# Routed experts in eight fixed passes of 256 rows, with the first layer turned round

**Profile.** One profiled execution on the slowest core, in us unless ns is written; L12 is line 12 of the kernel. 1 busy time (PEld: TensorE's weight loads), 2 busy tenths in 40 slices (PEclk: granted clock), 3 DMA queues, 4 the chain that ended last, 5 costly groups with the idle time before them and its releaser, 6 DMA issues.

```text
span 484.5 us, 8670 instructions
## 1 busy us (share of the span) xinstructions
PE 455.4 (94%) x2836; PEld 417.0 (86%) x2837; DVE 270.6 (56%) x535; ACT 176.9 (37%) x344; POOL 73.1 (15%) x112
## 2 busy tenths in 40 slices
PE   4899999999999999999999999879999999999994
PEld 3898889999999899999999998658888788887873
DVE  6978453664745632455655546546664747557221
ACT  2232253132331112443234421614574646547321
POOL 2023220020220002031312002201011011111111
PEclk9999899999999999999999988689999999999998
DMA  9999312308063009610420062235756383610110
GB/s 146 200 253 176 58 50 67 49 18 164 6 142 99 2 2 371 247 50 1 148 70 29 1 234 77 82 132 163 277 184 195 129 293 117 220 33 25 45 34 31
DMA packets 75200, 55.93 MB, mean 115 GB/s; under 512 B 52242, under 2 KB 70702, under 8 KB 75168
## 3 DMA queue, kind: packets, MB, share of 16 engines
q1 hardware_dynamic: 70992, 47.41, 36.9%
q0 software_dynamic: 1728, 4.73, 2.6%
q10 hardware_dynamic: 2448, 3.36, 2.4%
HBM read 48.99 MB, written 7.10 MB: 116 GB/s over the span
## 4 chain that ended last, share of the span: by engine, by line
PE 86%; DVE 6%; issue 3%; DMA 2%; ACT 1%; POOL 1%; SPq 0%; DVEq 0%; POOLq 0%
PE bank L1090 22%; PE bank L1092 20%; PE bank L1091 20%; PE bank L1322 3%; PE bank L1158 3%; PE bank L1107 2%; PE bank L1127 2%; PE bank L1143 2%; PE bank L1154 2%; DMA qb<-in_q 2%; PE bank L1245 2%; PE bank L1085 1%; PE bank L1202 1%; PE bank L1296 1%; DVE upto L853 1%
## 5 line engine op out<-in xcount | busy, mean ns | idle before, releaser
L709 ACT ACTIVATE hc_hi<-bank 128x384 fp32r<-128x384 f32 x48 | 23.5, 491 | 90.0 <-PE bank L1092 88.2
L912 DVE SCALAR_TENSOR_TENSOR hc_lo<-bank,hc_hi 128x384 fp32r<-128x384 f32 x48 | 26.6, 555 | 50.8 <-ACT hc_hi L709 50.5
L1090 PE MATMUL bank<-ut_hi,wc_hi 128*128 128x384 f32 x144 | 50.2, 348 | 1.0 <-DVE vt L921 1.0
L1036 DVE TENSOR_TENSOR expert_parts<-raw_expert,expert_parts x72 | 45.5, 685 | 8.0 <-ACT expert_parts L769 8.0
L1090 PE MATMUL bank<-hc_hi,wc_hi 128*128 128x384 f32 x144 | 49.1, 341 | 0.0
L1092 PE MATMUL bank<-ut_hi,wc_lo 128*128 128x384 f32 x144 | 48.8, 339 | 0.0
L1091 PE MATMUL bank<-ut_lo,wc_hi 128*128 128x384 f32 x144 | 48.8, 339 | 0.0
L769 ACT CAST expert_parts<-raw_expert x72 | 39.2, 616 | 25.8 <-PE bank L1092 17.8
L1092 PE MATMUL bank<-hc_hi,wc_lo 128*128 128x384 f32 x144 | 48.2, 335 | 0.0
L1091 PE MATMUL bank<-hc_lo,wc_hi 128*128 128x384 f32 x144 | 48.2, 335 | 0.0
L1090 PE MATMUL bank<-expert_parts,hT_hi 128*128 (+1 forms) x120 | 44.6, 372 | 0.0
(11 more groups left out here) (183 smaller groups left out, 967.8 us busy)
## 6 DMA issues: line engine op xcount, KB each, us to landing
raw_expert<-in_moe_w SPq DMA_DIRECT2D x16, 1536.0 KB, 7.0
route_sb<-in_moe_w_ch SPq DMA_DIRECT2D x10, 576.0 KB, 5.2
raw_late<-in_moe_w_ch SPq DMA_DIRECT2D x6, 576.0 KB, 4.6
xg<-sorted_rows ACTq DMA_DIRECT2D x17, 193.0 KB, 2.5
ab<-in_alpha SPq DMA_DIRECT2D x12, 192.0 KB, 5.5
kb<-in_k SPq DMA_DIRECT2D x12, 192.0 KB, 5.1
qb<-in_q SPq DMA_DIRECT2D x12, 192.0 KB, 5.0
vb<-in_v SPq DMA_DIRECT2D x12, 192.0 KB, 4.7
```

The source lines that it names most:

```text
L709: a.activation(hc[0][:, s[3], :], src[:, 0:TW], ACT.Relu).then_inc(mix_hi, 1)
L912: ins = d.scalar_tensor_tensor(lo, src, 0.0, hi.bitcast(F32), ALU.max, ALU.subtract)
L1036: ins = d.tensor_tensor(lo, whole, hi.bitcast(F32), ALU.subtract)
L1090: mm(dst, left[0], right[0], start=start, stop=False)
```

**Starting point.**

| | before |
|---|---|
| time, median of 3 runs | 481.6 us (481.46 to 483.92) |
| the profiled execution, its span | 484.5 us |
| PE busy | 455.4 us, 94% |
| DVE, ACT, POOL busy | 270.6, 176.9, 73.1 us |
| chain of waits | PE 86%, DVE 6%, issue 3%, DMA 2% |
| first rows loaded (issue) | 315.54 us |
| first product of the experts, end of the last | 319.9 us, 477.4 us |
| ACT starts to split the next expert at | 331.91, 352.35, 373.17, 393.97, 414.84, 435.64 us |
| ACT relu of each tile's first half at | 323.59, 333.70, 343.96, 354.15, 364.82, ... 469.34 us |

**Computes.**

```python
def _moe2_ref(x, w_gate, w_local, w1, w2):          # x (2, 768, 384), w1 (8, 384, 1024), w2 (8, 1024, 384)
    logits = np.einsum('bsd,de->bse', x, w_gate)
    local_gate = 1.0 / (1.0 + np.exp(-np.einsum('bsd,de->bse', x, w_local).squeeze(-1)))
    for b in range(B):
        prev_e = -1
        for s in range(S):
            fresh_e = int(np.argmax(logits[b, s]))
            if s == 0 or local_gate[b, s] < 0.5:
                e = fresh_e
            else:
                e = prev_e if prev_e >= 0 else fresh_e
            prev_e = e
            ls = logits[b, s] - logits[b, s].max()
            p = np.exp(ls)
            p /= p.sum() + 1e-09
            h = np.maximum(x[b, s] @ w1[e], 0.0)
            out[b, s] = p[e] * (h @ w2[e])
```

**Modification.** The tiles by plan become eight passes, one for each expert, each over the first 256 rows of that expert's region, in code with fixed addresses. Up to five more passes, for experts with more than 256 rows, are in conditional blocks that load and split the expert's weights again. In the first layer the weights w1 are held (128 x 128) and the turned rows (256 columns) stream, so the hidden values come out with the hidden index on the partitions, and the hidden transposes are gone; DVE takes the relu and the low part in one instruction. The rows that pad an expert's region are written as two blocks for each expert before the routed rows, not as one block behind its last row once the counts are known. The first rows are loaded from fixed addresses. The diff, cut to its core:

```diff
-        parts = take("expert_parts", 5 * EXPERT, F32R).rearrange("p (e n) -> p e n", e=5)
-        ODD = 3
-        at[0] = 7 * EXPERT
-
-        xg = [take(f"xg{i}", ROW) for i in range(2)]
-        y_out = [take(f"y_out{i}", D) for i in range(2)]
-        hh = [take(f"hh{i}", F // 2) for i in range(2)]
-        xT = [take(f"xT_{part}", D, F32R) for part in ("hi", "lo")]
-        hT = [[take(f"hT{i}_{part}", F // 2, F32R) for part in ("hi", "lo")] for i in range(2)]
+        parts = [[], []]
+        parts[0] = [take(f"expert_even_{part}", EXPERT, F32R) for part in ("hi", "lo")]
+        assert at[0] == 4 * EXPERT
+        hT = [take(f"hT_{part}", KF * PW, F32R).rearrange("p (m t) -> p m t", m=KF) for part in ("hi", "lo")]
+        xT = [take(f"xT_{part}", KD * PW, F32R).rearrange("p (k t) -> p k t", k=KD) for part in ("hi", "lo")]
+        assert at[0] <= 5 * EXPERT, at[0]
+        at[0] = 5 * EXPERT
+        parts[1] = [take(f"expert_odd_{part}", EXPERT, F32R) for part in ("hi", "lo")]
+        assert at[0] == 7 * EXPERT
+
+        xg = [[take(f"xg{i}{h}", ROW) for h in range(2)] for i in range(2)]
+        y_out = [take(f"y_out{h}", D) for h in range(2)]
...
+        def up_bank(q, g):
+            return bank[(q * KF // 2 + g) % 3]
+
+        def hT_pair(x, g):
+            return x[:, 2 * g:2 * g + 2, :]
+
+        def y_bank(q, h):
+            return bank[5 + (2 * q + h) % 3]
+
+        def xT_half(x, h):
+            return x[:, :, h * P:(h + 1) * P]
+
+        def turned_x(h):
+            return bank[3 + h][:, 0:D].rearrange("p (k t) -> p k t", k=KD)
...
+                    if n == NC:
+                        sp.wait_ge(consts, N_CONST)
+                        for e in range(E):
+                            for h in range(2):
+                                r = e * REGION + h * P
+                                sp.dma_start(sorted_rows[r:r + P, :], yrow[:]).then_inc(pads_out, 16)
...
+                    if ch == 0:
+                        pool.wait_ge(pads_out, 16 * 2 * E)
...
+            sp.wait_ge(plan_ok, 4)
+            for o in range(N_OVER):
+                q = E + o
+                e = sp.value_load(over_i[0:1, o:o + 1], min_val=0, max_val=E)
+                with sp.If(e < E):
+                    own = sp.value_load(own_i[0:1, o:o + 1], min_val=0, max_val=E - 1)
+                    sp.wait_ge(split_ok, q - 1)
...
+                    sp.wait_ge(yrow_ok, 2 * (q - 1))
+                    sp.wait_ge(meta_ok, 2 * (q - 1))
+                    row = sp.value_load(row_i[0:1, o:o + 1], min_val=0, max_val=(E - 1) * REGION + N_OVER * PW)
+                    for h in range(2):
+                        sp.dma_start(xg[q % 2][h], sorted_rows[bass.ds(row + h * P, P), :]).then_inc(xg_in[q % 2][h], 16)
+                    for h in range(2):
+                        sp.wait_ge(xg_in[q % 2][h], 16 * (q // 2 + 1))
...
+            load_rows(0)
+            load_rows(1)
+            for h in range(2):
+                transposed(0, h)
+
+            for q in range(E):
+                n = q + 1
+                for g in range(KF // 2):
+                    hidden(q, g)
+                    if g == 0 and 1 <= q < E - 1:
+                        act.wait_ge(yrow_ok, 2 * q)
+                        act.wait_ge(meta_ok, 2 * q)
+                        load_rows(n)
+                        act.wait_ge(w_in[n], 32)
+                        act.wait_ge(y2_ok, 2 * q)
+                    if 1 <= q < E - 1 and g < 3:
+                        split_hi(n, 2 * g)
+                        split_hi(n, 2 * g + 1)
+                if n < E:
+                    for h in range(2):
+                        transposed(n, h)
+                    if q:
+                        for c in range(6, N_SPLIT):
+                            split_hi(n, c)
...
+            def hidden(q, g):
+                dve.wait_ge(hhi_ok, q * KF // 2 + g + 1)
+                d.scalar_tensor_tensor(hT_pair(hT[1], g), up_bank(q, g)[:, :].rearrange("p (m t) -> p m t", m=2), 0.0,
+                                       hT_pair(hT[0], g).bitcast(F32), ALU.max, ALU.subtract).then_inc(hT_ok, 1)
+
+            def transposed(q, h):
+                dve.wait_ge(xhi_ok, 2 * q + h + 1)
+                d.tensor_tensor(xT_half(xT[1], h), turned_x(h), xT_half(xT[0], h).bitcast(F32),
+                                ALU.subtract).then_inc(xT_ok, 1)
+
+            def finish(q, h):
+                dve.wait_ge(y2_ok, 2 * q + h + 1)
+                if q:
+                    dve.wait_ge(scattered, (2 * q + h - 1) * 16)
+                d.tensor_scalar(y_out[h], y_bank(q, h)[:, 0:D], xg[q % 2][h][:, D:D + 1], None,
                                 ALU.mult).then_inc(yrow_ok, 1)
 
...
+            for c in range(0, 6):
+                split_piece(1, c)
+            for h in range(2):
+                transposed(0, h)
+            for q in range(E):
+                n = q + 1
+                for g in range(KF // 2):
+                    hidden(q, g)
+                    if n < E and g < 3:
+                        for c in (2 * g, 2 * g + 1):
+                            split_piece(n, c + (6 if n == 1 else 0))
+                if n < E:
+                    for h in range(2):
+                        transposed(n, h)
+                    if n > 1:
+                        for c in range(6, 10):
+                            split_piece(n, c)
+                finish(q, 0)
+                if 1 < n < E:
+                    for c in range(10, N_SPLIT):
+                        split_piece(n, c)
+                finish(q, 1)
...
-                for i in range(KD):
-                    last = up(0, i)
-                last.then_inc(s1_ok, 1)
-                up(1, 0)
-                turn(0)
-                for i in range(1, KD):
-                    last = up(1, i)
-                last.then_inc(s1_ok, 1)
-                x_transpose(1 - par, next_loads)
-                pe.wait_ge(hT_ok, t * 2 + 1)
-                if not (first or second):
-                    pe.wait_ge(yrow_ok, t - 1)
-                down(0)
-                turn(1)
-                for m in range(1, 4):
-                    down(m)
-                pe.wait_ge(hT_ok, t * 2 + 2)
-                for m in range(4, KF):
-                    last = down(m)
...
+            def x_transpose(q):
+
+                for h in range(2):
+                    pe.wait_ge(xg_in[q % 2][h], 16 * (q // 2 + 1))
+                    for i in range(KD):
+                        last = tr(bank[3 + h][:, i * P:(i + 1) * P], xg[q % 2][h][:, i * P:(i + 1) * P], ident[:])
+                    last.then_inc(x_T, 1)
+
+            def up(q):
+
+                hi, lo = parts[q % 2]
+                pe.wait_ge(xT_ok, 2 * q + 2)
+                pe.wait_ge(split_ok, q + 1)
+                for g in range(KF // 2):
+                    n = q * KF // 2 + g
+                    if n >= 3:
+                        pe.wait_ge(hT_ok, n - 2)
+                    for j in range(2):
+                        for i in range(KD):
+                            o = i * F + (2 * g + j) * P
+                            last = split_mm(up_bank(q, g)[:, j * PW:(j + 1) * PW], (hi[:, o:o + P], lo[:, o:o + P]),
+                                            [x[:, i, :] for x in xT], i == 0, i == KD - 1)
+                    last.then_inc(up_ok, 1)
+
+            def down(q, h):
+                hi, lo = parts[q % 2]
+                if 2 * q + h >= 3:
+                    pe.wait_ge(yrow_ok, 2 * q + h - 2)
+                for m in range(KF):
+                    cols = slice(KD * F + m * D, KD * F + (m + 1) * D)
+                    pe.wait_ge(hT_ok, q * KF // 2 + m // 2 + 1)
+                    last = split_mm(y_bank(q, h)[:, 0:D], [x[:, m, h * P:(h + 1) * P] for x in hT],
+                                    (hi[:, cols], lo[:, cols]), m == 0, m == KF - 1)
                 last.then_inc(y2_ok, 1)
-
...
             keep_busy(20)
             pe.wait_ge(plan_ok, 4)
...
+            pe.wait_ge(rows_ok, NCH)
+            for n in range(len(groups) - len(MIX), len(groups)):
+                wait_drained(pe, n)
+            x_transpose(0)
+            for q in range(E):
+                up(q)
+                if q + 1 < E:
+                    x_transpose(q + 1)
+                down(q, 0)
+                down(q, 1)
+            for o in range(N_OVER):
+                e = pe.value_load(over_i[0:1, o:o + 1], min_val=0, max_val=E)
+                with pe.If(e < E):
+                    x_transpose(E + o)
+                    up(E + o)
+                    down(E + o, 0)
+                    down(E + o, 1)
```

More of the change, by code:

```diff
@@ L50 @@
 NTOK = B * S
[L51 to L54, removed]
+PW = 2 * P
+N_OVER = (NTOK - 1) // PW
+REGION = NTOK + PW
 ROW = D + 2
@@ L321, in build @@
         sw = route_take(2)[0:E + 1]
-        tno = route_take(N_PLAN)[0:E + 1]
-        picks = route_take(2 * N_PLAN)[0:E + 1].rearrange("p (a t) -> p a t", a=2)
```

(172 more changed lines are left out.)

110 lines of the change are left out of this document (31 added, 79 removed).

**Outcome.** The kernel needs nearly the same time, 0.47% less.

Over 20 runs of each, the changed kernel took 481.2 us (median; 479.62 to 489.33) and the kernel before 482.95 us (480.94 to 488.13). Four of the changed kernel's executions fell in the chip's slower state and are left out of the ratio, which is 0.9953 with a 95% interval of 0.9930 to 0.9975: faster by about 2.3 us (the medians of all executions lie 1.75 apart), where 13 were forecast.

What follows compares the result with a forecast made beforehand. TensorE was taken to bound the kernel where the change acts: eight passes at 143 us plus 1.5 for half clock give 144.5 against 157.5, 13 less, with start and tail unchanged; 468.5 us predicted, range 463 to 477.

Steps and rivals of the forecast that it cites:

- a pass at 17.9 us: Expert passes: 8.35 us first layer, 8.3 second layer, about 0.7 row transposes, 0.5 seams; two tiles take 20.8 us.
- weight loads keep up at 0.11: First-layer products: 128-column products with new weights follow at 0.11 us, so loads barely keep up with 0.116 us products.
- row transposes and seams: Within each pass on TensorE: row transposes cost about 0.7 us and the seams 0.5.
- the hidden transposes at its 1.2 us a tile: Between the layers: sixteen hidden transposes per two tiles go, with the switches round them near 1.2 us a tile.
- The rival: First layer: weight loads or three banks waiting for DVE hold products to 0.17 us; adds 33, 501 in all; slower 0.08.
- no expert has over 256 rows: Expert passes: one expert has one tile, seven have two, none overflows, so eight passes run and conditional ones are skipped.
- the 11 and 13.5 reckoned: Work per pass: ACT some 11 us, DVE 13.5, both below 17.9, so splits and loads should stay hidden.
- Start and tail stay: Either side of the passes: first rows still wait for the last scatter; the end is one scatter and skipped branches.
- skipped branches: Tail: the unused conditional passes are skipped; the end is one scatter and these branches, with no time put on them.
- one more half: Start: after the last routed rows' scatter, one more half has to be turned before the first product, +0.5 us.

**Why the prediction was wrong.**

It was wrong on the time: 468.5 us was forecast, 13 less than before, with a range of 463 to 477, and 481.2 was measured, about 2.3 less than before. The direction was right, but a gain of 0.5% is one that the forecast would have called the same, with a chance of 0.04.

**The passes were right.** The forecast priced a pass at 17.9 us, from products that cost by their columns (0.116 us for 256) because weight loads keep up at 0.11. Measured were 0.12 us a product and 17.6 us a pass, with TensorE busy without a gap. That is partly two small errors that cancel: 72 products at 0.12 are 8.6 us and not 8.35, and row transposes and seams together were nearer 0.7 than 1.2. Of the 2.9 us by which the forecast's pass is shorter than two tiles, the hidden transposes at its 1.2 us a tile explain only 2.4. From first to last product it went from 157.5 to 142.6 us, 14.9 less; 13 were forecast. The rival, by which weight loads or the three banks would hold each product to 0.17 us, did not come. That no expert has over 256 rows was right too: eight passes ran, no conditional one. ACT and DVE worked 9.5 and 12.1 us a pass, less than the 11 and 13.5 reckoned.

**"Start and tail stay" was the step that failed.** The forecast put nothing for either side of the passes. It looked at the dependencies between the pieces of work and not at what runs beside them or between them. The main cause of the measured time is that most of the 14.9 us won in the passes was lost around them: in the traces 3.9 us between the last routed rows and the first product, 4.3 us after the last product, and 1.9 us between the first and the last routed rows. Three things did it:

1. *The start.* DVE's first six pieces of the second expert's split (each subtracts the rounded part of 512 columns of weights from the whole) were moved ahead of the first turned rows, into time when DVE has nothing else to do. They ran from 311.63 to 315.31 us, and while they did, GpSimd could not write out the last routed rows: one scatter took 4.42 us where it had taken 0.97, until 316.16. With the six pieces put back behind the first turned rows, and nothing else changed, it took 0.96, the first product came 10.7 us after the last rows and not 14.8, and the kernel took 476.3 us. GpSimd's register loads, which ran in the same microseconds, are not the cause: with them moved away instead, the scatter still took 4.42. The Trainium skill, "SBUF — State Buffer", "SBUF: two separate sides", says that a DVE instruction with two inputs in SBUF and a GpSimd instruction that reads SBUF exclude each other for a whole instruction, since they share a pair of ports. The traces agree: each piece reads the whole and the high part from SBUF, and the scatter ended 0.85 us after the last of the six. The longer wait also cost clock: 6.8 us at 1.2 GHz from 322.8 us, 4.8 of them in the passes, gone when the pieces were put back, worth 2.0 us.

2. *The tail.* The forecast counted the unused conditional passes as skipped branches that cost nothing. On TensorE each is a branch over a body of some 250 instructions (126 products, each with its weight load), and four of the five took 2.3 to 2.8 us, with a load of instructions each; the last ended at 478.6 us, 3.6 after GpSimd was through. In the kernel before, the skipped tiles lay in a loop, no block of 16 KiB was loaded at them, and their branches took 0.2 us. With the five nested, so that one branch passes over all, the time from the last product to the end fell from 11.4 to 8.0 us and the kernel took 478.0 us. The Trainium skill, "Runtime: NRT & Kernel Launch", "Instruction fetch mechanics", says that a taken branch whose target lies outside the two pages held must wait for the target page. The trace agrees, with 16 KiB loaded at each of the four long branches; skipping an unused pass is such a taken branch.

3. *Before either.* GpSimd's program changed a little ahead of this point (one fill fewer, one wait more), and a load of 8 KiB of instructions now fell between the first chunk's routed rows and their scatter (at 211.97 us): 3.5 us from rows to scatter where it had been 0.5. TensorE waited 2.2 us for it and then ran 3.4 us at half clock. The forecast did not look at this part at all. With sixteen fills that nobody needs put at GpSimd's start, on top of the split put back and the branches nested, the load was gone from that place, the scatter started 1.1 us after its rows, and from the first chunk's rows to the last chunk's it took 95.5 us where it had taken 99.3. The wait for the padding blocks was still there, so it was not that. The traced execution of the kernel before had a stretch of half clock of its own between the same two points (3.4 us at 286 us), so that against it the loss was 1.9 us.

With the split put back and the branches nested the kernel took 472.75 us, ratio 0.9768 (0.9713 to 0.9823), about 9 us less than the changed kernel, with the same eight passes. That shows losses 1 and 2 as the main cause. With the sixteen instructions as well it took 470.4, ratio 0.9761 (0.9675 to 0.9847): the times do not show this third gain, the traces do (478.9, 468.9 and 464.7 us of span). Both medians lie in the range forecast.

**A smaller error: one more half.** The forecast named 0.5 us for turning a second half of the rows before the first product, but its sum leaves it out (481.6 less 13 is 468.6). It was right in size: from the first load's issue to the first product it is 4.4 us in the kernel before and 4.7 with the stall and the branches mended. It did not show because that load follows the start of the last scatter after 2.9 us where it was 3.5. The padding by plan is not the reason: in the kernel before the blocks that the load waited for had landed at 314.3 us and the last rows at 315.2. What is the reason stays open.

**What to carry to other kernels.**

Work with two inputs in SBUF that is moved into an idle stretch of DVE can hold up what GpSimd does there, by 3.4 us in this case: look at that stretch of GpSimd before moving it, a scatter on the critical path above all. A conditional block that is not taken still costs its branch, 2.3 to 2.8 us each for the large unrolled bodies here: nest them when the first unused one implies the rest. Where a saving is much smaller in the time than in its own stage, compare the two traces at a few fixed moments; the loss shows as a segment that grew, and engine records without busy time (branches, drains) belong to that comparison.

**What the runs showed of the hardware.**

- Six DVE instructions of 0.67 us in a row, with both inputs in SBUF, held up one indirect scatter on GpSimd for as long as they lasted (4.42 us instead of 0.97, ended 0.85 us behind the last of them); with the six moved away it took 0.96.
- Of five untaken conditional blocks of some 250 instructions each on TensorE, the first cost 0.36 us in its branch and the others 2.3 to 2.8 (up to 3.1 when the same kernel was traced again); one branch over all five cost 3.7.
- Sixteen GpSimd instructions that nobody needs, added at the start, took a load of instructions out of the gap before a scatter. The trace was 4.2 us shorter; the medians do not show it.
- A wait of 2.2 us on TensorE was followed by 3.4 us at 1.2 GHz, a wait of 4.3 by 6.8. With both waits gone, so were both stretches.
- TensorE products of float32r operands (float32 rounded for TensorE), each with new weights, start 0.11 us apart at 128 columns, 0.12 at 256, 0.17 at 384 and 0.23 at 512. From 256 columns on they go nearly by their columns; at 128 they don't.
